# The largest gate logit over the partitions, found on TensorE instead of GpSimd, and GpSimd's splits around group 1 in another order

## What was changed

VectorE's maximum along each partition is turned into one row by a TensorE transpose into PSUM bank 7, reduced to one number by VectorE, and spread to all partitions by a TensorE product with a row of ones; both TensorE instructions stand inside the second half of group 0's outputs. GpSimd's `partition_all_reduce` is gone. GpSimd splits the late first products in the order Q = 0, Q = 1, with w1's first half of group 1 between them, and w2 of group 1 before `split_products(1, 1, 0)`. TensorE's order of `first_products` follows, with the PSUM banks exchanged. `packed_products(1, 0, ...)` move from after tile 4 to after tile 5. One wait for freed PSUM banks moves from chunk 0 of the last batch's scores to chunk 3 (for the bank that it uses) and to before the late first products.

```diff
--- before.py
+++ after.py
@@ -156,7 +156,7 @@
         LAST_TR, LAST_S2B = (5, 4, 3, 2, 5), (4, 5, 7, 6, 4)
 
         GWB, LG, LGT = 7, (2, 3, 4, 5), 0
-        FIRST_GB = [[2, 2], [6, 0]]
+        FIRST_GB = [[2, 2], [0, 6]]
 
         YB, HB, GB = 0, 2, 6
         COLB = 7
@@ -190,7 +190,7 @@
         lg_copied = sem("lg_copied")
         lgT_full = sem("lgT_full")
         top_part = sem("top_part")
-        top_ready = sem("top_ready")
+        top_turned, top_one, top_ready = sem("top_turned"), sem("top_one"), sem("top_ready")
         neg_top_ready = sem("neg_top_ready")
         gate_exp = sem("gate_exp")
         col_part = sem("col_part")
@@ -465,16 +465,12 @@
                     for Q in range(QUADS):
                         split_heads(0, Q)
 
-            split_first(3, 1, 1)
-            split_first(4, 0, 1)
-            pool.wait_ge(first_full, 4)
-            for Q in range(QUADS):
-                split_heads(1, Q)
+            split_first(3, 0, 1)
+            split_heads(1, 0)
+            split_first(4, 1, 1)
+            split_heads(1, 1)
+            split_w2(1, 1)
             split_products(1, 1, 0)
-            pool.wait_ge(top_part, 1)
-            nc.gpsimd.partition_all_reduce(top[:, 1:2], top[:, 0:1], P, bass.bass_isa.ReduceOp.max
-                                           ).then_inc(top_ready, 1)
-            split_w2(1, 1)
             for Q in range(QUADS):
                 pool.wait_ge(g_full, Q + 1)
                 split_heads(2, Q)
@@ -665,12 +661,12 @@
                 exp2(B - 1, c)
             relu(0, 0, 0, 0)
             exp2(B - 1, 4)
-            shift_first(3, 1, 1, range(0, 4))
+            shift_first(3, 0, 1, range(0, 4))
             relu(0, 0, 0, 1)
-            shift_first(3, 1, 1, range(4, 8))
+            shift_first(3, 0, 1, range(4, 8))
             relu(0, 0, 1, 0)
             relu(0, 0, 1, 1)
-            shift_first(4, 0, 1)
+            shift_first(4, 1, 1)
             a_chunk(B - 1, 0)
             for c in range(1, NC):
                 a_chunk(B - 1, c)
@@ -1016,8 +1012,11 @@
             lo_of_hidden(0, 1, 1, 1)
             for t in range(UT):
                 output(0, UT + t, copied)
+                if t == 4:
+                    dve.wait_ge(top_turned, 1)
+                    nc.vector.tensor_reduce(top[0:1, 1:2], bank(COLB, P)[0:1, :], AX.X, ALU.max).then_inc(top_one, 1)
             dve.wait_ge(top_ready, 1)
-            nc.vector.tensor_scalar(top[:, 2:3], top[:, 1:2], -1.0, None, ALU.mult).then_inc(neg_top_ready, 1)
+            nc.vector.tensor_scalar(top[:, 2:3], bank(COLB, 1), -1.0, None, ALU.mult).then_inc(neg_top_ready, 1)
 
             for g in range(1, UNSCALED):
                 expert_group(g, added, sinkhorn)
@@ -1183,7 +1182,8 @@
                 if b == B - 1:
                     if c == 0:
                         pe.wait_ge(s2_taken, n)
-                        wait_evacuated(pe, range(LAST - 3, LAST))
+                    if c == 3:
+                        wait_evacuated(pe, [u for u in range(LAST - 3, LAST) if unit_bank(u) == LAST_S2B[c]])
                     if c == 4:
                         pe.wait_ge(s2_taken, n - 3)
                 elif n >= 2:
@@ -1385,10 +1385,11 @@
             hidden(0, 0, 0, 0, weights(0, 0, 0, 0), (a_hi, a_lo))
             pe.wait_ge(s2_taken, batches + 5)
             hidden(0, 0, 0, 1, weights(0, 0, 0, 1), (a_hi, a_lo))
+            wait_evacuated(pe, range(LAST - 3, LAST))
             pe.wait_ge(pp_split, 4 * B)
+            first_products(0, 1)
+            pe.wait_ge(gw_ready, 2 * B)
             first_products(1, 1)
-            pe.wait_ge(gw_ready, 2 * B)
-            first_products(0, 1)
             hidden(0, 0, 1, 0, weights(0, 0, 1, 0), (a_hi, a_lo))
             hidden(0, 0, 1, 1, weights(0, 0, 1, 1), (a_hi, a_lo))
             pe.wait_ge(w2_ready, 2)
@@ -1397,7 +1398,7 @@
             def last_of_attention(t):
                 if t >= 4:
                     turn_a(last_batch, t - 4)
-                if t == 4:
+                if t == 5:
                     packed_products(1, 0, 0)
                     packed_products(1, 0, 1)
 
@@ -1415,7 +1416,17 @@
             packed_products(1, 1, 1)
             hidden(0, 1, 1, 1, weights(0, 1, 1, 1), (a_hi, a_lo))
             pe.wait_ge(top_part, 1)
-            outputs(0, 0, 1)
+
+            def largest_logit(t):
+                if t == 3:
+                    pe.wait_ge(g_raw_ready, QUADS + 1)
+                    nc.tensor.transpose(bank(COLB, P)[0:1, :], top[:, 0:1], ident[:]).then_inc(top_turned, 1)
+                if t == 6:
+                    pe.wait_ge(ones_ready, 1)
+                    pe.wait_ge(top_one, 1)
+                    mm(bank(COLB, 1), ones[0:1, :], top[0:1, 1:2]).then_inc(top_ready, 1)
+
+            outputs(0, 0, 1, largest_logit)
 
             def expert_group(g, par):
                 last = isinstance(g, int) and g == MOE_GROUPS - 1
```

## The computation

```python
# attention through 32 packed keys per head, then a mixture of 8 experts, then an MLP
p_packed = sm_attn(p, k, v)
x = sm_attn(q, p_packed, p_packed)          # -> x: 2304 tokens x 512

logits = x @ w_gate                          # 2304 x 8
logits = logits - logits.max()               # one maximum over all tokens and experts
P = np.exp(logits)
for _ in range(8):                           # Sinkhorn
    P /= P.sum(1, keepdims=True) + 1e-09
    P /= P.sum(0, keepdims=True) + 1e-09
    P *= N / E
for e in range(E):
    out += P[:, e:e + 1] * (np.maximum(x @ w1[e], 0.0) @ w2[e])

r = np.maximum(out @ w_in, 0.0)
return (s * (r * r) + b) @ w_out
```

## The kernel as it stood

| quantity | value |
|---|---|
| median of 3 runs | 1815.31 us (1815.03 to 1815.63) |
| the profiled execution | time 1815.86 us, span 1814.0 us |
| TensorE (PE) busy | 1773.4 us, 98% |
| VectorE (DVE) busy | 922.5 us, 51% |
| ScalarE (ACT) busy | 712.3 us, 39% |
| GpSimd (POOL) busy | 629.0 us, 35% |
| longest waits of PE, whole span | 6.4 us for POOL g_parts L437, 5.8 us in 9 for DVE acc L947, 5.3 us in 5 for the load of k, 2.8 us in 2 for DVE a_parts L827 (before the last scores and before the gate logits) |

### One profiled run, no edit

How to read it: one execution, slowest core, us unless ns; L and a number is a source line. 1 busy time by engine, 2 the same in 40 slices (tenths; PEclk the granted TensorE clock), 3 DMA queues, 4 the chain that set the end, 5 groups by cost and what they waited for, 6 DMA issues and landing times.

```text
span 1814.0 us, 27426 instructions
## 1 busy us (share of the span) xinstructions
PE 1773.4 (98%) x10194; PEld 1566.6 (86%) x10194; DVE 922.5 (51%) x1408; ACT 712.3 (39%) x1574; POOL 629.0 (35%) x401
## 2 busy tenths in 40 slices
PE   7988999999999999999999999999999999999999
PEld 5677888988988888888888898898888898888898
DVE  4653764445445445445445545545446544554445
ACT  4454446453454444344344345345343221122121
POOL 1244345344434444434444443534441110111100
PEclk9999999999999999999999999999999999999999
DMA  9702111112111112111112111111101000000002
GB/s 212 166 23 60 36 35 36 35 44 49 37 44 35 35 35 58 35 46 35 35 35 51 41 46 35 35 35 40 41 23 31 16 13 23 23 23 23 0 0 104
DMA packets 97288, 78.42 MB, mean 43 GB/s; under 512 B 43744, under 2 KB 84704, under 8 KB 97248
## 3 DMA queue, kind: packets, MB, share of 16 engines
q1 hardware_dynamic: 97248, 77.89, 17.9%
HBM read 73.16 MB, written 4.72 MB: 43 GB/s over the span
## 4 chain that ended last, share of the span: by engine, by line
PE 91%; DVE 3%; ACT 2%; issue 2%; POOL 1%; SPq 1%; DMA 0%; DVEq 0%; POOLq 0%
PE PS L1092 90%; DVE acc L947 1%; PE PS L1110 1%; SPq L328 0%; DVE h_lo L1067 0%; POOL w_lo L414 0%; DMA k_raw<-k_dram 0%; PE PS L1346 0%; DVE gate L924 0%; ACT g_raw L517 0%; ACT a_parts L517 0%; POOL g_parts L437 0%; ACT first_raw L517 0%; ACT mlp_f L722 0%; DVE a_parts L827 0%
## 5 line engine op out<-in xcount | busy, mean ns | idle before, releaser
L1092 PE MATMUL PS<-w_hi,h_hi 128*128 128x512 f32 x1440 | 564.9, 392 | 6.6 <-DVE acc L947 5.8
L1092 PE MATMUL PS<-w_lo,h_hi 128*128 128x512 f32 x1440 | 562.3, 390 | 0.0
L1092 PE MATMUL PS<-w_hi,h_lo 128*128 128x512 f32 x1440 | 561.7, 390 | 0.0
L952 DVE SCALAR_TENSOR_TENSOR acc<-PS,gate,acc 128x512 f32<-128x512 f32 x504 | 377.7, 749 | 267.1 <-PE PS L1092 267.1
L1092 PE MATMUL PS<-a_parts,g_parts 128*128 128x288 f32 x3072 | 439.6, 296 | 7.0 <-POOL g_parts L437 6.4
L654 ACT ACTIVATE h_hi<-PS 128x576 fp32r<-128x576 f32 x256 | 167.2, 653 | 683.6 <-PE PS L1092 682.8
L1092 PEld LDWEIGHTS PS<-a_parts,g_parts 128*128 128x128 f32 x3072 | 420.0, 189 | 12.4 <-POOL g_parts L437 6.8
L517 ACT ACTIVATE g_raw<-PS 32x256 f32<-32x256 f32 x992 | 373.2, 376 | 13.9
L933 DVE SCALAR_TENSOR_TENSOR h_lo<-PS,h_hi 128x576 fp32r<-128x576 f32 x256 | 193.9, 757 | 336.9 <-ACT h_hi L654 336.9
L1092 PEld LDWEIGHTS PS<-w_hi,h_hi 128*128 128x128 f32 x1440 | 270.2, 188 | 69.1 <-DVE h_lo L1067 7.8
L1092 PEld LDWEIGHTS PS<-w_hi,h_lo 128*128 128x128 f32 x1440 | 270.4, 188 | 57.9
(11 more groups left out here) (125 smaller groups left out, 1197.0 us busy)
## 6 DMA issues: line engine op xcount, KB each, us to landing
stage<-moe_w_dram SPq DMA_DIRECT2D x96, 512.0 KB, 4.9
out_dram<-acc SPq DMA_DIRECT2D x18, 256.0 KB, 2.0
k_raw<-k_dram SPq DMA_DIRECT2D x16, 256.0 KB, 6.1
q_raw<-q_dram SPq DMA_DIRECT2D x16, 256.0 KB, 5.4
v_raw<-v_dram SPq DMA_DIRECT2D x4, 1024.0 KB, 6.5
stage<-moe_w_in_dram SPq DMA_DIRECT2D x16, 256.0 KB, 2.9
stage<-moe_w_out_dram SPq DMA_DIRECT2D x8, 512.0 KB, 3.4
k_tail<-k_dram SPq DMA_DIRECT2D x4, 128.0 KB, 5.0
```

The source lines that it names most:

```text
L952: return nc.vector.scalar_tensor_tensor(out=dst, in0=y, scalar=share, in1=dst, op0=ALU.mult, op1=ALU.add)
L1092: return nc.tensor.matmul(dst, lhsT, rhs, start=start, stop=stop)
```

## A guess before measuring

TensorE, busy 98% of the span, was taken to bound the kernel. Terms: 8.6 + 2.3 + 1.0 + 2.0 - 0.5 - 1.0 = 12.4 us less, so 1803 us, range 1799 to 1809 us.

## Measured

Faster: a run takes 0.68% less time than it did.

The kernel after takes 1803.46 us (median of 4 runs, 1802.78 to 1804.10), against 1815.47 us for the kernel before in the same set: ratio 0.9932, 95% interval 0.9915 to 0.9949, 12.0 us less. In a second set it was 1802.89 against 1815.91 us, ratio 0.9931 (0.9918 to 0.9945), 13.0 us less. The profiled execution has a span of 1801.0 us, where before had 1814.0.

A forecast was written before the change was run, and what follows sets the result against it.

The forecast's parts named there:

- the unexplained 6.76 us: GpSimd before group 1: late start of the subtraction behind the next cast, marked issue, read as belonging to the maximum over partitions.
- 6.4 us of gap and 2.2 us of low clock before group 1: TensorE before and in group 1: idle until g_parts arrive, then 24 products at clock 0.50; both to be removed.
- 2.3 us for the wait on w_lo: The 2.28 us wait on w_lo, to go by packed products one tile later and the first head half split earlier.
- 1.0 us of the wait on a_parts at the gate logits: Gate logits: ACT's copies start sooner, worth about 1 us of the wait on a_parts.
- 2.0 us for the scores' wait: Before the last batch's scores: about 1.2 of the 1.70 us gap, perhaps 0.8 us of low clock behind it.
- 0.5 us for the additions on TensorE: Added on TensorE: a transpose, a one-column product and two waits, costing 0.5 us.
- 1 us of new waits: No place fixed: about 1 us of the gain expected to turn into new waits on ACT or DVE.

## Looking back

### Why the prediction was right

The forecast was 1803 us in a range of 1799 to 1809, and the kernel took 1803.46 us. The main cause of the 12 us: GpSimd's `partition_all_reduce` is recorded with 0.38 us, but the subtraction behind the next cast then starts 6.8 us late, and this stood on the way to the operands of group 1, for which TensorE idled 6.37 us and then ran 2.2 us longer at half clock. With the reduction alone left out (a copy of one column in its place) the kernel took 1808.03 us against 1816.62, which is 8.6 of the 12 us. The other 3 to 4 us come from the reorderings, which took away the wait on w_lo and the half clock behind the early gaps. The mechanism was foreseen. That the sum came out so close is in part luck: the gap before the scores and the gate logits gave 0.9 us less than priced, which was made up by 0.5 us less of new waits and by 0.8 us more of half clock behind the scores. Point by point:

- **That the unexplained 6.76 us belong to the reduction: right.** Without the reduction the subtraction starts 0.08 us after its cast. With only the maximum moved to TensorE the kernel took 1808.13 us. With all reorderings and the reduction kept, the pause was 6.88 us, the gap 3.14 us, and the time 1807.83 us.
- **6.4 us of gap and 2.2 us of low clock before group 1: right.** The forecast had GpSimd's g_parts end near 158 us, held by ACT's copies, and TensorE arrive near 161; they ended at 156.7, behind a wait on ACT's copies, and TensorE began group 1 at 160.24. TensorE's step to group 1 is 5.81 us shorter, which is 6.37 less the 0.56 us of the additions, and the next step 2.21 us. That the clock fell because of the idle time was shown by filling the gap with useless products: the 24 products behind it took 3.47 us instead of 5.56, and the kernel 1.7 us less, though the gap's end had not moved. The 2.2 us are one profile's figure: in the six profiles with an unfilled gap of 3.14 to 7.10 us before group 1 the 24 products took 4.73 to 6.13 us. The Trainium skill ("TensorE: Matmul & The Clock Gate", Part 1) says that an idle array falls to 1.2 GHz and activity brings it back; this agrees.
- **2.3 us for the wait on w_lo: right in size.** The step that holds it is 2.53 us shorter. Two edits share it: moving the packed products one tile later, alone, shrank the wait to 0.70 us and the kernel to 1813.01 from 1815.63 us; with the new split order the wait is gone (the order was never changed alone). This gain reaches the end although the larger gap lies behind it, since GpSimd's chain to that gap starts from what TensorE computes (the packed products and the logits).
- **1.0 us of the wait on a_parts at the gate logits: wrong wait, smaller size.** I took it for ACT's copies being late. It is still 1.12 us (1.13 before). The first logits go into the PSUM bank of the fourth of the five last turns, and that bank is free only behind VectorE's copy of an output (0.69 us) and the low part of this turn (0.59 us). What went was the 0.43 us wait on ACT's copies of the logits, which now begin 1.74 us behind the first logit product instead of 2.33; the step gained 0.59 us. With the banks of the logits taken in the order in which they come free, and ACT's order changed with it, the 1.12 us went.
- **2.0 us for the scores' wait: mis-sized in both parts** (1.2 of gap, 0.8 of low clock). The gap shrank by 0.68 us, not 1.2: 1.02 us stay, which the profile calls issue (ACT's copy of the turned packed values ends 0.65 us before the scores begin, so I take that for the wait, without having tried it). And 0.47 us came back as waits on VectorE. The wait moved alone left the kernel at 1815.52 against 1815.63 us (ratio 0.9990 to 1.0008). The profiles of before and after do differ by 1.63 us there, by the clock; but other profiles have the same 1.70 us gap at full clock, so that this is not this edit's in every execution. In three of those five the half clock stood behind the next gap, the wait on w_lo, as it did with the scores' wait moved alone; none of the five profiles in which that wait is gone and the scores' gap is 1.02 us shows it in either place.
- **0.5 us for the additions on TensorE: right**, 0.56 us. The two waits on VectorE opened no gap.
- **1 us of new waits: half of it found**, the 0.47 us named above; nothing new shows in group 1.

The parts don't add up one by one: the maximum's move alone gives 8.5 us, all the rest alone 8.8 us, both 12 to 13, because either of them shortens the gap before group 1 (to nothing, and to 3.14 us). The prediction's sum was right for the whole change, since it priced the gap once. By steps of the two profiles, the gap with its clock and the additions made 8.0 us (foreseen 8.1), w_lo 2.5 (2.3), the logits 0.6 (1.0), and the scores' gap with what it gave back 0.2 (1.2, less 1.0 for new waits): 11.3 us, and 1.6 us of half clock behind the scores (0.8), whose place varies between executions.

### What to carry to other kernels

A record of a GpSimd library instruction can be far shorter than its price: look at the idle time marked "issue" before it and behind its neighbours, and put such an instruction where nothing that the critical engine needs stands behind it, or do its work on other engines. Where TensorE bounds, price an idle gap together with the slow products behind it. Before writing off an early gain because a later gap will swallow it, follow the later gap's chain back: if it starts from the engine that got faster, the gain passes through.

### What the runs showed of the hardware that was not expected

- The reduction over partitions costs twice: 5.47 to 6.33 us before it (the data being ready) and 6.6 to 7.4 us behind it, at the first subtraction, against 0.38 us on its record. Two in a row pay once; with one at the start of the kernel and one later, both show the idle time before them (6.33 and 5.91 us). The cast between the reduction and the subtraction runs at once (0.27 us behind it), so the second pause goes with the subtraction and not with whatever comes next. That code is loaded at each turn is my reading; no row shows the loading itself.
- The Trainium skill ("GPSIMD Engine Reference", 4 When to use GPSIMD) lists reductions across partitions as something only GpSimd can do. Here a TensorE transpose (0.27 us), a VectorE reduction (0.27 us) and a product with ones (0.38 us for its two passes) did it, for 0.56 us of TensorE's time; the measurement decides. GpSimd's reduction did no harm either where it stood behind g_parts (1802.28 us, against 1802.89 with the maximum on TensorE).
- Short gaps on TensorE are followed by a stretch at half clock in some executions and not in others. Behind the same gap of 1.70 us the 40 scores took 6.45 us in three profiles (the kernel before, the doubled reduction, and the maximum and the packed products moved) and 4.83 us in five others. Behind the wait on w_lo of 2.27 to 2.29 us the stretch to the gate logits took 10.36 to 10.40 us in four profiles and 8.81 or 8.82 in three. No profile was slow in both places: of the six with both gaps, two were slow behind the first, three behind the second and one behind neither. The five profiles whose gaps in this part of the kernel are all 1.12 us or less show no such stretch there. Each such stretch costs 1.6 us. The half clock isn't gone from every run, though: of the nine runs of the kernel after one had a mean granted clock of 0.998 and took 1804.65 us, and of the five with the late reduction and the new order at the logits one had 0.997 and took 1805.36. Where in those two runs the clock fell isn't known.
